# Soft mixture of experts behind a linear-attention recurrence: a running softmax over tokens, chunk by chunk

**Profiler page.** One profiled execution on the slowest core, in us unless ns is written; L12 is line 12 of the kernel. 1 busy time (PEld: TensorE's weight loads), 2 busy tenths in 40 slices (PEclk: granted clock), 3 DMA queues, 4 the chain that ended last, 5 costly groups with the idle time before them and its releaser, 6 DMA issues.

```text
span 404.2 us, 12771 instructions
## 1 busy us (share of the span) xinstructions
PE 388.3 (96%) x5214; PEld 337.4 (83%) x5214; DVE 237.6 (59%) x395; ACT 207.5 (51%) x367; POOL 46.5 (12%) x87
## 2 busy tenths in 40 slices
PE   6879999999998799999999999999999999999997
PEld 6767888788873233699999999999999999999996
DVE  8355676575561640287866556655655675556562
ACT  5434566566642120587656456455545555555552
POOL 7521343423200110000000000000000000000000
PEclk9898999999996899999999999999999999999999
DMA  5866796696819999900002000200200020002002
GB/s 126 245 209 206 226 320 223 232 310 235 284 54 325 374 374 402 379 21 2 1 2 78 1 2 0 78 0 0 76 2 0 0 78 0 0 0 79 0 0 79
DMA packets 29014, 50.74 MB, mean 126 GB/s; under 512 B 3776, under 2 KB 23232, under 8 KB 28608
## 3 DMA queue, kind: packets, MB, share of 16 engines
q1 hardware_dynamic: 28992, 50.44, 36.7%
HBM read 45.71 MB, written 4.72 MB: 125 GB/s over the span
## 4 chain that ended last, share of the span: by engine, by line
PE 94%; DVE 2%; issue 2%; POOL 1%; ACT 0%; DVEq 0%
PE out_ps L1215 50%; PE score_ps L917 6%; PE h_ps L1197 6%; PE y_ps L955 4%; PE y_ps L940 4%; PE kt_ps L905 4%; PE x_ps L899 3%; PE wide L1134 3%; PE inc_ps L928 3%; PE wide L1159 3%; PE x_ps L892 1%; PE x_ps L885 1%; PE wide L1086 1%; PE wide L1145 1%; PE wide L1180 1%
## 5 line engine op out<-in xcount | busy, mean ns | idle before, releaser
L1215 PE MATMUL out_ps<-w_hi,act_hi 128*128 128x384 f32 x384 | 130.1, 339 | 0.0
L1215 PE MATMUL out_ps<-w_lo,act_hi 128*128 128x384 f32 x384 | 130.0, 339 | 0.0
L1215 PE MATMUL out_ps<-w_hi,act_lo 128*128 128x384 f32 x384 | 130.0, 339 | 0.0
L859 DVE TENSOR_TENSOR act<-relu_h 128x512 f32<-128x512 f32 x96 | 66.4, 692 | 75.0 <-ACT relu_h L637 75.0
L637 ACT ACTIVATE relu_h<-h_ps 128x512 f32<-128x512 f32 x96 | 57.4, 598 | 91.9 <-PE h_ps L1197 90.9
L1215 PEld LDWEIGHTS out_ps<-w_lo,act_hi 128*128 128x128 f32 x384 | 72.1, 188 | 4.3
L1215 PEld LDWEIGHTS out_ps<-w_hi,act_hi 128*128 128x128 f32 x384 | 71.9, 187 | 0.3 <-issue 0.2
L1215 PEld LDWEIGHTS out_ps<-w_hi,act_lo 128*128 128x128 f32 x384 | 72.0, 188 | 0.0
L864 DVE TENSOR_TENSOR act_lo<-act,act_hi 128x512 fp32r<-128x512 f32 x96 | 66.4, 692 | 4.6 <-ACT act_hi L640 1.0
L640 ACT ACTIVATE act_hi<-relu_h 128x512 fp32r<-128x512 f32 x96 | 60.8, 634 | 3.9
L718 DVE TENSOR_TENSOR scores<-score_ps,ident_sub 128x512 f32<-128x512 f32 x24 | 16.6, 692 | 39.3 <-PE score_ps L917 39.3
(11 more groups left out here) (168 smaller groups left out, 408.1 us busy)
## 6 DMA issues: line engine op xcount, KB each, us to landing
w_sb<-in_w SPq DMA_DIRECT2D x21, 512.0 KB, 4.5
w_room<-in_w SPq DMA_DIRECT2D x4, 1536.0 KB, 13.8
keys_in<-in_rkv_n SPq DMA_DIRECT2D x24, 192.0 KB, 4.6
recept<-in_rk_t SPq DMA_DIRECT2D x48, 96.0 KB, 3.7
values<-in_rkv_n SPq DMA_DIRECT2D x24, 192.0 KB, 3.1
out_dram<-y_sb SPq DMA_DIRECT2D x5, 768.0 KB, 3.5
w_x<-in_w SPq DMA_DIRECT2D x2, 1536.0 KB, 14.0
w_w<-in_w SPq DMA_DIRECT2D x4, 768.0 KB, 10.3
```

What stands on the lines that cost most here:

```text
L859: nc.vector.tensor_tensor(act[f % 2][:, :], relu_h[f % 2][:, :], relu_h[f % 2][:, :], ALU.mult).then_inc(act_done, 1)
L1215: last = nc.tensor.matmul(out_ps[t][:, 0:DM], a[f % 4][:, tok], w[:, f], start=(f == 0 and i == 0), stop=(f == NF - 1 and i == 2))
```

**Starting point.**

- time, median of 3: 405.18 us
- time of the profiled execution: 405.94 us
- its span: 404.2 us
- TensorE (PE) busy: 388.3 us, 96%
- VectorE (DVE) busy: 237.6 us, 59%
- ScalarE (ACT) busy: 207.5 us, 51%
- GpSimd (POOL) busy: 46.5 us, 12%
- moved by DMA: 50.74 MB

**Reference program.**

```python
# 1: recurrence, r, k, v: (4, 8, 768, 48)
for t in range(S):
    cur = einsum('bhd,bhe->bhde', u[None] * kt, vt)
    y[:, :, t] = einsum('bhd,bhde->bhe', rt, state + cur)
    state = w[None, :, :, None] * state + einsum('bhd,bhe->bhde', kt, vt)
x = y.transpose(0, 2, 1, 3).reshape(3072, 384)
# 2: soft mixture, phi (384, 32), 8 experts of 4 slots, w1 (8, 384, 1024), w2 (8, 1024, 384)
logits = x @ phi
d = exp(logits - logits.max(0, keepdims=True))      # softmax over tokens
d /= d.sum(0, keepdims=True) + 1e-09
slot_input = d.T @ x
slot_out[e] = maximum(slot_input[e] @ w1[e], 0) @ w2[e]
x = softmax_over_slots(logits) @ slot_out
# 3: feed-forward, w_in (384, 2048), w_out (2048, 384)
out = square(maximum(x @ w_in, 0)) @ w_out
```

**Change tried.** x is held for one chunk only. For each chunk c the peak so far, the weights `exp(logits - peak)` and the gather are done during the recurrence, spread over units of the chunk behind; the running sum `slot_in` is multiplied by `exp(old peak - new peak)` before the chunk's gather is added. The last chunk is done behind the recurrence. The turn of a unit's y into x comes three units late (`LAG`) and not one. Key transposes and their copy move to the end of a unit, the pair logits from the second unit of a chunk to the end of the first, in `score_ps`. The room that x leaves holds the second weights (w2) of three experts, which are loaded in 24 pieces during the recurrence; three others are loaded when it ends, and two later as before. Queries have 2 buffers and not 4. Behind the recurrence TensorE also multiplies a constant by itself while it would wait.

```diff
-Q_BUFS = HP
+Q_BUFS = 2
-W2_ROOM = 4
+W2_PRE = 3
+LAG = 3
-    x_sb = place("x_sb", [P, TILES, XC])
+    w2_pre = place("w2_pre", [P, W2_PRE, KE, DM])
+    x_sb = place("x_sb", [P, B, XC])
+    disp = place("disp", [P, B, SLOTS])
...
@@ sync: load loop
+            def load_early(piece):
+                e, k = piece // KE, piece % KE
+                sp.dma_start(w2_pre[:, e, k], w2[e][P * k:P * (k + 1)]).then_inc(w2_in[e], 16)
...
                     sp.dma_start(w1_sb[:, e, k], w1[e][P * k:P * (k + 1)]).then_inc(w1_in, 16)
+                load_early(piece)
...
@@ scalar
+            def weigh(d):
+                sc.wait_ge(peak_done, d + 2)
+                if d > 0:
+                    nc.scalar.activation(fade, peaks[d % 2], ACT.Exp, bias=peaks[(d + 1) % 2], scale=-1.0).then_inc(fade_done, 1)
+                sc.wait_ge(dsub_done, d + 1)
+                nc.scalar.activation(disp[:, :, :], disp[:, :, :], ACT.Exp).then_inc(disp_done, 1)
...
-                if n >= 2:
-                    keep_x(n - 2, x_ps)
-                if hp == 1 and n + 1 < UNITS:
-                    keep_keys(n + 1)
                 copy_y(n - 1)
-                if c > 0 and hp == 1:
-                    keep_logits_t(c - 1, x_ps)
                 if n + 1 < UNITS:
-                    if hp != 1:
-                        keep_keys(n + 1)
                     scale_bonus(n + 1)
...
                 if c > 0 and hp == 1:
                     keep_logits(c - 1, x_ps)
+                if c > 0 and hp == HP - 1:
+                    weigh(c - 1)
+                if n + 1 < UNITS:
+                    keep_keys(n + 1)
+                if n >= LAG:
+                    keep_x(n - LAG, x_ps[:, :])
+                if c > 0 and hp == 0:
+                    keep_logits_t(c - 1, score_ps[:, 0:BANK])
@@ vector
+            def tile_peaks(d):
+                nc.vector.reduce_max(pm4[:, :, :], logits[:, d * B:(d + 1) * B, :].rearrange("p t s -> p s t").unsqueeze(1)
+                                     .broadcast_to([P, QUADS, SLOTS, B]), AX.X).then_inc(pm_done, 1)
+            def new_peak(d, bank):
+                nc.vector.reduce_max(peaks[0] if d == 0 else chunk_peak, bank[:, 0:P], AX.X).then_inc(peak_read, 1)
...
+            def below_peak(d, bank):
+                nc.vector.tensor_tensor(disp[:, :, :], logits[:, d * B:(d + 1) * B],
+                                        bank[:, 0:SLOTS].unsqueeze(1).broadcast_to([P, B, SLOTS]),
+                                        ALU.subtract).then_inc(dsub_done, 1)
+            def add_chunk(d, bank):
...
+                    nc.vector.scalar_tensor_tensor(slot_in[:, :], slot_in[:, :], fade, bank[:, 0:XC],
+                                                   ALU.mult, ALU.add).then_inc(slot_in_done, 1)
...
@@ tensor, the loop over chunks and pairs
                     own_step(n - 1, (hp - 1) % HP)
                     if hp == 1:
-                        keys_step(n + 1, (hp + 1) % HP)
-                        pe.wait_ge(x_done, n + 1)
-                        pair_logits(x_ps)
+                        pe.wait_ge(lt_done, c + 1)
...
                     scores_step(n, hp)
-                    if hp != 1:
-                        keys_step(n + 1, (hp + 1) % HP)
+                    if hp == HP - 1:
+                        pe.wait_ge(peak_done, c + 1)
...
+                        spread_peaks(x_ps)
                     carried_step(n, hp)
                     state_step(n + 1, (hp + 1) % HP)
+                    carried_rest(n, hp)
                     if hp == 1:
-                        pe.wait_ge(lt_done, c + 1)
                         token_logits(x_ps)
-                    carried_rest(n, hp)
+                    if hp == HP - 1:
+                        pe.wait_ge(disp_done, c + 1)
+                        gather(x_ps)
+                    keys_step(n + 1, (hp + 1) % HP)
...
-                    turn_step(n - 1, (hp - 1) % HP)
+                    turn_step(n - LAG, (hp - LAG) % HP)
+                    if hp == 0:
+                        pair_logits(score_ps[:, 0:BANK])
+                    if hp == HP - 2:
+                        turn_peaks(score_ps[:, 0:P])
...
@@ tensor, behind the loop
+            pair_logits(x_ps[:, :])
+            turn_x(HP - 1, inc_ps[:, BANK:2 * BANK])
+            token_logits(y_ps)
+            keep_awake(4, x_ps)
+            turn_peaks(y_ps[:, BANK:BANK + P])
+            keep_awake(4, x_ps)
+            spread_peaks(kt_ps)
+            keep_awake(4, x_ps)
+            gather(y_ps)
+            keep_awake(3, x_ps)
```

More of the change, by code:

```diff
@@ L85, in program @@
     slot_t = place("slot_t", [P, KD, SLOTS])
-    ones = place("ones", [SLOTS, P])
+    ones = place("ones", [SUB, P])
+    slot_in = place("slot_in", [P, XC])
+    pm4 = place("pm4", [P, QUADS, SLOTS])
+    diag = place("diag", [SUB, SLOTS])
     w1_at = cursor[0]
     w1_sb = place("w1_sb", [P, NW, KD, FE])
-    x_at = cursor[0]
-    x_sb = place("x_sb", [P, TILES, XC])
+    pre_at = cursor[0]
+    w2_pre = place("w2_pre", [P, W2_PRE, KE, DM])
     room_at = cursor[0]
@@ L100, in program @@
     values = [place(f"values{i}", [P, B, 2 * D]) for i in range(V_BUFS)]
+    kn_pow = place("kn_pow", [P, HP, 2, D])
+    assert cursor[0] <= w2_at + 4 * (W2_X - W2_PRE) * KE * DM
+    cursor[0] = w2_at + 4 * (W2_X - W2_PRE) * KE * DM
+    loads_end = cursor[0]
     state_a = place("state_a", [P, HP, B, D])
[L102 to L107, removed]
+    state_b = place("state_b", [P, HP, B, D])
+    state_next = place("state_next", [P, HP, B, D])
     x_t = place("x_t", [P, HP, B, P])
+    x_sb = place("x_sb", [P, B, XC])
+    disp = place("disp", [P, B, SLOTS])
+    logits_t = place("logits_t", [P, B, P])
     q_pow = place("q_pow", [P, HP, SUB])
-    logits_t = place("logits_t", [P, B, P])
-    state_next = place("state_next", [P, HP, B, D])
     phi_sb = place("phi_sb", [P, 2, HP, SLOTS])
-    kn_pow = place("kn_pow", [P, HP, 2, D])
     w_sb = place("w_sb", [P, HP])
@@ L126, in program @@
     w1_last = place("w1_last", [P, KD, FE], at=room_at)
-    w2_room = place("w2_room", [P, W2_ROOM, KE, DM], at=place.end)
+    w2_room = place("w2_room", [P, W2_X - W2_PRE, KE, DM], at=place.end)
     assert 2 * B * P == FE and R_BUFS == 2 * KD
     assert place.end == loads_end and w2_at == room_at + 4 * KD * FE
-    experts_at = place.end
-    slot_in = place("slot_in", [P, XC], at=experts_at + 4 * TILES * SLOTS)
+    out_t = place("out_t", [P, KD, P], at=place.end)
     hid = place("hid", [P, GROUPS, FE], at=place.end)
-    hid_t = place("hid_t", [P, GROUPS, KE, QUADS, PER], at=place.end)
+    gin_hi = place("gin_hi", [P, BANK], F32R, at=place.end - 4 * GROUPS * FE)
+    gin_lo = place("gin_lo", [P, BANK], F32R, at=place.end)
+    hid_t = place("hid_t", [P, GROUPS, KE, QUADS, PER], at=place.end + 4 * (GROUPS * FE - 2 * BANK))
     sel = place("sel", [P, QUADS, 3 * HALF], at=place.end)
@@ L138, in program @@
     pick4 = place("pick4", [P, GROUPS, QUADS, SLOTS], at=place.end)
+    mix4 = place("mix4", [P, TILES, 4, SLOTS], at=place.end)
     assert place.end <= nc.sbuf_usable_end
     slot_out = hid
[L142 to L150, removed]
+    gin = place("gin", [P, FF], F32R, at=pre_at)
     w2_w1 = place("w2_w1", [P, E - W2_X, KE, DM], at=w1_at)
@@ L155, in program @@
     w_out_sb = place("w_out_sb", [P, NF, DM], at=place.end)
-    assert place.end <= x_at
+    assert place.end <= pre_at
     w_hi = place("w_hi", [P, NF, DM], F32R, at=room_at)
@@ L248, in program @@
         wide_clear = sem("wide_clear")
[L250 to L253, removed]
+        online_clear = sem("online_clear")
+        pm_done = sem("pm_done")
+        pm_mm = sem("pm_mm")
+        peak_read = sem("peak_read")
+        peak_done = sem("peak_done")
+        peak_mm = sem("peak_mm")
         dsub_done = sem("dsub_done")
+        fade_done = sem("fade_done")
         disp_done = sem("disp_done")
[L256 to L259, removed]
+        gather_mm = sem("gather_mm")
         slot_in_done = sem("slot_in_done")
@@ L361, in _ @@
                     sp.dma_start(w1_sb[:, e, k], w1[e][P * k:P * (k + 1)]).then_inc(w1_in, 16)
+                load_early(piece)
+            for piece in range(UNITS - HP + 1, W2_PRE * KE):
+                load_early(piece)
             for k in range(KD):
@@ L367, in _ @@
             sp.wait_ge(y_done, UNITS + 1)
-            for e in range(W2_X):
-                if e == W2_ROOM:
-                    sp.wait_ge(slot_mm, 1)
+            for e in range(W2_PRE, W2_X):
                 sp.dma_start(w2_of(e), w2[e].rearrange("(k p) d -> p k d", p=P)).then_inc(w2_in[e], 16)
@@ L741, in advance @@
                     ve.sem_inc(state_next_done, 1)
+            def tile_peaks(d):
+                ve.wait_ge(lg_free, d + 2)
+                nc.vector.reduce_max(pm4[:, :, :], logits[:, d * B:(d + 1) * B, :].rearrange("p t s -> p s t").unsqueeze(1)
+                                     .broadcast_to([P, QUADS, SLOTS, B]), AX.X).then_inc(pm_done, 1)
```

(121 more changed lines are left out.)

71 lines of the change are left out of this document (41 added, 30 removed).

**After the run.** The kernel needs nearly the same time, 0.43% less.

The changed kernel takes 403.45 us (median of 20 runs, 401.41 to 406.62) beside 405.60 us for the kernel before (20 runs, 402.89 to 408.77) in the same comparison: ratio 0.9957, 95% interval 0.9937 to 0.9977. It is faster by 0.4%, clear of the measurement's uncertainty and well within 1%. The profiled execution took 404.07 us, with a span of 402.3 us where that of before was 404.2.

What follows compares the result with a forecast made beforehand. It took TensorE to bound the recurrence and a serial chain over ScalarE, VectorE and TensorE the stretch behind it. 405.2 - 6.5 (tail) - 1 (clock) + 6.3 (moved work) + 0.8 (waits) = 404.8 us, range 399.0 to 410.5 us.

Steps and rivals of the forecast that it cites:

- TensorE bounds the recurrence: Recurrence: TensorE is the limit, busy 19.91 of 20 us at full clock, DMA engines at 0.78; removed work comes back there.
- 1.25 us of new work: Recurrence: the softmax work moved in costs 1.25 us per chunk, 6.3 us for five chunks.
- 0.16 us of waits per chunk: Recurrence: TensorE may be held up in some units, allowed 0.8 us in all.
- The gather: Recurrence: four of the gather's instruction pairs at full clock take about 0.7 us; eight took 2.79 us at half clock.
- The transpose and the spread of the peak: Recurrence: a peak transpose costs about 0.3 us and the spread of the peak about 0.25 us.
- the copy to x_t: Recurrence: this 597 ns copy loses 0.59 us of slack and may hold TensorE up in some units.
- the strongest way to a slower kernel: Recurrence: ScalarE delays TensorE 0.25 us in each of 24 units, DMA near 0.9: 411 us; slower by over 1%, chance 0.27.
- The whole recurrence: Recurrence: 6.3 us for five chunks of added work plus 0.8 us allowed for TensorE being held up.
- The tail: Behind the recurrence: five of six gathers, a peak search, the correction factor and wide clears leave the 14.83 us chain, saving 6.5 us.
- The last chunk's chain: Behind the recurrence: copies, logits, a peak, one exponential, one gather and one addition remain, about 8.3 us.
- The kept clock: First expert products, 80 instructions in 10.46 us: with the clock kept up they give back about 1 us.
- fewer transfers behind the recurrence: Behind the recurrence: transfers shrink by 4.7 MB, worth nothing directly because nothing on the chain waits for them.

**Why the prediction was right in its number and not in its reason.**

The forecast was 404.8 us, most likely no change by 1%; measured were 403.45 us, 0.4% faster. The main cause of that outcome isn't in the forecast at all: the feed-forward behind the change runs 3.1 us faster, with the same instructions, because the change moved its buffers in SBUF. Sixteen of its blocks take 37.12 us and not 37.54 to 37.65. With the buffers put back to their old addresses the changed kernel took 405.72 us, 0.2% above the kernel before and not to be told from it (0.9990 to 1.0057); with the buffers alone moved the kernel before took 403.03 us, a ratio of 0.9959. The rewritten softmax by itself gains nothing measurable. So the number came close by luck: the forecast's own terms came out 1.6 us worse than it had them, and an effect that it doesn't have made up for that.

Point by point:

- That TensorE bounds the recurrence, so that work moved there is paid in full: right. It is busy for 19.22 of 20 us, and every later chunk grew by 1.27 us, from 17.02 to 18.29. The forecast had 1.25 us of new work and 0.16 us of waits per chunk, and here the sum was better than its parts. The gather, put at 0.7 us, measured 0.65 us when it was done twice. The transpose and the spread of the peak, put at 0.55 us, take under 0.2 us on the chain; instead TensorE's idle time in a chunk grew by 0.6 us, from 0.09 to 0.68, where the copy of the pair logits (0.61 us on ScalarE) and the addition to slot_in (0.63 us on VectorE) now stand on the chain, and not at the copy to x_t where the forecast looked for it. A ScalarE that holds up every unit by 0.25 us, the strongest way to a slower kernel, did not happen: of the four units of a chunk one got 0.3 us shorter and one grew by 0.05.
- The whole recurrence was to cost 7.1 us and cost 8.4 in the profiles. The excess lies in the first chunk, which was 3.5 us longer (25.58 and 22.11 us) and began 1.0 us earlier; with the recurrence of before it varied between 22.1 and 27.3 us from profile to profile, so this excess is within its spread. Putting off the early loads of second weights left the time at 402.88 us, so they aren't shown to be the cause; that of the stops in the first chunk stays open.
- The tail, put at 6.5 us less, was the mis-sized term: up to the first expert product it gave 5.5 us. The last chunk's chain, from the last own products to the end of slot_in, took 9.4 us and not the 8.3 that it was given (129.22 to 138.58 us). The peaks of the tiles, which the code computes four times over, take 1.05 us of it on VectorE, the token logits 1.09 us, and a group of constant matmuls of 1.09 us stands just ahead of the gather. Without the constant matmuls the gather starts 0.8 us behind the spread of the peak, so that group is 0.3 us too long.
- The kept clock, put at 1 us, gave 1.7 us in the first expert products alone. Without the constant matmuls the kernel took 407.71 us, 1.0074 of the kernel before: they carry the tail's gain, since without them the clock falls to 0.50 and the expert products take 11.28 us and not 8.77.
- That fewer transfers behind the recurrence are worth nothing directly, because nothing on the chain waits for them, was true of the kernel before and misleading for the new one. With those loads moved back behind the recurrence it took 407.99 us (1.0069): TensorE waits 4.9 us, and the products behind the wait run partly at half clock. The early loads win nothing by themselves, but they let the shorter tail count. In the kernel before, with the new places, constant matmuls in the pauses of the tail and the clears moved, but without more room for the loads, TensorE met the same wait, 2.0 us, and the time stayed at 402.78 us.

So the three terms of the sum came out at +8.4, -5.5 and -1.7 us, which is +1.2 us where the forecast had -0.4, and the missing -3.1 us turned it into a gain.

**What to carry to other kernels.**

Compare the untouched stages of two profiles before explaining a difference by the edit: a change that moves addresses can change a matmul stage that it never mentions. Before work is moved from a stage with pauses into a full one, fill the pauses and reorder them in place: the old softmax with constant matmuls in its pauses, moved clears, 0.6 MB loaded earlier and w_hi and w_lo at the new addresses took 401.13 us (0.9879), and beat the running softmax in the form measured here (0.9957). A wait that nobody shows today may stand just behind the one that is being shortened, so compute when the bytes land, and count a wait twice when the clock falls behind it.

**What the runs showed of the hardware.**

- The place of fp32r operands in SBUF changes the rate of a dense stream of 128x384 matmuls at full clock by 1.1 to 1.4%: 192 of them, with 16 of 512 columns, took 37.11 us at the best places, and 37.54 or 37.65 at the old ones. Moving the moving operand (w_hi, w_lo) by 2112 bytes gave the whole (37.11), moving the stationary one (act_hi, act_lo, with relu_h, act and y_sb) by 2208 gave 37.33, and both gave 37.23 in the same kernel. No run isolates the rule.
- In this kernel TensorE stops in the first pass of its long loop, for up to 3.0 us at a time (2.49 in the changed kernel), and for no more than 0.6 us in later ones; with it the first chunk varies by 5 us between profiles, while later ones repeat within 0.1 us where the DMA engines aren't full. With DMA at 1.01 one chunk took 18.74 us and not 18.3.
- Loads of second weights behind the recurrence ran at 371 to 376 GB/s in windows of 5 us, and a later window with weights of the feed-forward at 423. The Trainium skill, "DMA: Bandwidth & Descriptors", Specifications, gives about 358 GB/s as the limit of HBM for one core; here, with one core at work, the trace shows more.
